# Half of an expert's second-layer weights in a freed stretch of x's region, two loads moved ahead of small copies, one dummy product left out

**Profile.** One profiled execution on the slowest core, in us unless ns is written; L12 is line 12 of the kernel. 1 busy time (PEld: TensorE's weight loads), 2 busy tenths in 40 slices (PEclk: granted clock), 3 DMA queues, 4 the chain that ended last, 5 costly groups with the idle time before them and its releaser, 6 DMA issues.

```text
span 318.1 us, 7838 instructions
## 1 busy us (share of the span) xinstructions
PE 307.5 (97%) x2987; PEld 219.9 (69%) x2987; DVE 211.8 (67%) x443; ACT 139.0 (44%) x293; POOL 65.4 (21%) x62
## 2 busy tenths in 40 slices
PE   7899999999999999999998999999999999999995
PEld 3577777777777885334234888778888888888883
DVE  3888988988889566621258877475566656566672
ACT  1466666766666642111137554343324232532431
POOL 0533433434335001000007964000000000000000
PEclk9999999999999999999999999999999999999999
DMA  7999999999999699999999000030003000300202
GB/s 221 394 386 344 351 365 411 371 383 387 373 397 323 251 396 372 374 363 415 420 415 419 32 2 0 1 132 2 0 0 134 0 0 0 135 1 0 99 2 74
DMA packets 18032, 69.56 MB, mean 219 GB/s; under 512 B 4176, under 2 KB 5712, under 8 KB 14416
## 3 DMA queue, kind: packets, MB, share of 16 engines
q1 hardware_dynamic: 18000, 69.14, 57.5%
HBM read 64.41 MB, written 4.46 MB: 216 GB/s over the span
## 4 chain that ended last, share of the span: by engine, by line
PE 76%; DMA 8%; DVE 7%; issue 4%; SPq 1%; ACT 1%; POOL 1%; DVEq 0%; ACTq 0%; POOLq 0%; PEldq 0%
PE ps L834 18%; PE ps L837 18%; DMA win<-moe_w_in 6%; PE ps L540 6%; PE ps L585 5%; PE ps L737 4%; PE ps L809 4%; DVE sc L1089 3%; PE ps L577 3%; PE ps L556 3%; PE ps L596 2%; PE ps L531 2%; PE ps L550 2%; DMA cst<-consts 2%; PE ps L571 2%
## 5 line engine op out<-in xcount | busy, mean ns | idle before, releaser
L837 PE MATMUL ps<-wlo,gg 128*128 128x512 f32 x204 | 80.5, 395 | 0.0
L834 PE MATMUL ps<-whi,gg 128*128 128x512 f32 x204 | 80.3, 393 | 0.0
L1293 DVE SCALAR_TENSOR_TENSOR nt<-uu,ps 128x512 f32<-128x512 f32 (+2 forms) x80 | 48.4, 607 | 47.5 <-ACT uu L996 47.1
L996 ACT ACTIVATE uu<-ps 128x512 f32<-128x512 f32 (+2 forms) x80 | 42.9, 538 | 83.5 <-PE ps L809 77.0
L447 POOL TENSOR_TENSOR sc<-sc,mx 128x640 f32<-128x640 f32 x32 | 40.1, 1253 | 54.0 <-DVE mx L1094 54.0
L1304 DVE TENSOR_TENSOR gg<-nt,ps 128x512 fp32r<-128x512 f32 (+2 forms) x80 | 47.9, 601 | 0.1
L834 PEld LDWEIGHTS ps<-whi,gg 128*128 128x128 f32 x204 | 38.4, 188 | 8.8
L837 PEld LDWEIGHTS ps<-wlo,gg 128*128 128x128 f32 x204 | 38.3, 188 | 8.0
L1089 DVE TENSOR_TENSOR sc<-ps,cst 128x640 f32<-128x640 f32 x32 | 26.2, 820 | 7.1 <-PE ps L540 3.7
L809 PE MATMUL ps<-cT,Pst 128*128 128x512 f32 (+2 forms) x80 | 28.9, 362 | 0.1
L585 PEld LDWEIGHTS ps<-vv,eT 128*64 128x64 f32 x512 | 18.7, 136 | 13.4 <-issue 11.0
(11 more groups left out here) (130 smaller groups left out, 381.1 us busy)
## 6 DMA issues: line engine op xcount, KB each, us to landing
w<-moe_w SPq DMA_DIRECT2D x11, 2048.0 KB, 11.0
vv<-v_t SPq DMA_DIRECT2D x8, 1170.0 KB, 7.5
w<-moe_w SPq DMA_DIRECT2D x16, 512.0 KB, 11.0
kT<-k_t SPq DMA_DIRECT2D x16, 416.0 KB, 5.9
out<-oo SPq DMA_DIRECT2D x17, 256.0 KB, 2.2
qT<-q_t SPq DMA_DIRECT2D x16, 256.0 KB, 7.4
win<-moe_w_in SPq DMA_DIRECT2D x4, 1024.0 KB, 18.1
wout<-moe_w_out SPq DMA_DIRECT2D x3, 1024.0 KB, 22.7
```

The costliest lines, as they stand in the source:

```text
L834: pe.matmul(o, g, hi, start=(c == 0), stop=False)
L837: mm = pe.matmul(o, g, lo, start=False, stop=(c == NC - 1))
L996: nc.scalar.activation(uu[c % 2][:, 0:width], cols(h_bank(i, c), width), ACT.Square, scale=(1.0 / 3) ** 0.5).then_inc(square_ready, 1)
L1293: nc.vector.scalar_tensor_tensor(out=nt[c % 2][:, 0:width], in0=uu[c % 2][:, 0:width], scalar=1.0, in1=cols(h_bank(i, c), width), op0=ALU. ...
```

**Starting point.**

| | before |
|---|---|
| median of 3 runs | 320.29 us (319.95 to 322.51) |
| the profiled execution | 319.94 us, its span 318.1 us |
| TensorE (PE) busy | 307.5 us, 97% of the span |
| VectorE (DVE), ScalarE (ACT), GpSimd (POOL) busy | 67%, 44%, 21% |
| DMA rate in the 40 slices of the span, slices 13 to 23, GB/s | 323 251 396 372 374 363 415 420 415 419 32 |
| HBM read | 64.41 MB |

**Reference program.**

```python
x = attention(q_l, k_l, v_l, q_g, k_g, v_g)    # 4 batches, 8 heads: 2304 tokens x 512
# soft mixture of 8 experts with 4 slots each
logits = x @ phi                               # 2304 x 32
d = softmax(logits, axis=0)
slot_input = (d.T @ x).reshape(8, 4, 512)
for e in range(8):
    h = np.maximum(slot_input[e] @ w1[e], 0.0) # w1[e]: 512 x 1024, 2 MB
    slot_out[e] = h @ w2[e]                    # w2[e]: 1024 x 512, 2 MB
x = softmax(logits, axis=1) @ slot_out.reshape(32, 512)
# feed forward, 2304 tokens
h = x @ w_in                                   # 512 x 2048, 4 MB
out = (h - np.tanh(h)) @ w_out                 # 2048 x 512, 4 MB
```

**Change tried.** Three tiles of `x`'s region are placed elsewhere (`slotT` on `xg`, `soT` on `phi_sb`, `hidT1` on the last 4 KB of the expert-7 slab). The 8 KB per partition that this frees take the first half (1 MB) of the second-layer weights of expert 4, which are loaded once the slot inputs are ready; their issues in the first two of the four later parts fall away. The loads of first-layer weights 4 and 5 are issued ahead of `spread_global(NB, 0)`. The last group of w_out waits for the end of the second layer, since it lies where `hidT1` now is. The dummy product behind the slot inputs is left out.

```diff
@@ -96,7 +96,9 @@
         slabC = [C0 + 4 * SLAB * n for n in range(7)]
         mask_at = at[0] + 4 * C_MASK
         cst = place("cst", [P, C_END], F32)
+        phi_at = at[0]
         phi_sb = place("phi_sb", [P, 4, 32], F32)
+        xg_at = at[0]
         xg = [place(f"xg{n}", [P, D], F32) for n in range(2)]
         warm = place("warm", [P, 2], F32)
         region = at[0]
@@ -152,12 +154,14 @@
         at[0] = X0
         cTh = place("cTh", [P, NT * P], F32R)
         cT = place("cT", [P, NT * P], F32R)
+        at[0] = X0 + 4 * SLAB
+        w2_front = place("w2_front", [P, 4, DM], F32)
         slots = place("slots", [P, DM], F32)
-        slotT = place("slotT", [P, 4, 32], F32)
+        slotT = place("slotT", [P, 4, 32], F32, xg_at)
         hid = place("hid", [P, FE], F32)
-        hidT = [place(f"hidT{n}", [P, 8, P], F32) for n in range(2)]
+        hidT = [place("hidT0", [P, 8, P], F32), place("hidT1", [P, 8, P], F32, slabB[3] + 4 * SLAB - 32 * P)]
         so = slots
-        soT = place("soT", [P, 4, 32], F32)
+        soT = place("soT", [P, 4, 32], F32, phi_at)
         front = place("front", [P, DM], F32, mask_at)
         xT_last = place("xT_last", [P, 4, P], F32, mask_at)
 
@@ -380,10 +384,11 @@
                 spread_global(i, 1)
 
             load_w1(sp, 3, w1_loaded, w1s[3][:])
-            spread_global(NB, 0)
             sp.wait_ge(scores_ready, U * (NB + 1))
             load_w1(sp, 4, w1_each_loaded[4], w1s[4][:])
+            sp.wait_ge(weighed_ready, U * NB + GQ[0] + 1)
             load_w1(sp, 5, w1_each_loaded[5], w1s[5][:])
+            spread_global(NB, 0)
             spread_global(NB, 1)
             load_w1(sp, 6, w1_each_loaded[6], w1s[6][:])
             for half in range(2):
@@ -392,11 +397,13 @@
                 sp.dma_start(w1s[7][:, c], w1[7, :, c]).then_inc(w1_each_loaded[7], 16)
             sp.wait_ge(front_in_ready, 1)
             load_w2(sp, 3, w2_loaded, w2s[3][:])
+            sp.wait_ge(slot_in_ready, 1)
+            sp.dma_start(w2_front[:], w2[4].rearrange("(p c) d -> p c d", c=8)[:, 0:4]).then_inc(w2_half_loaded[0], 16)
 
             for part in range(4):
                 c = slice(2 * part, 2 * part + 2)
                 sp.wait_ge(*((w1_part_used, part + 1) if part < 3 else (hidden_ready, 1)))
-                for e in range(4, NE):
+                for e in range(5 if part < 2 else 4, NE):
                     sp.dma_start(w2s[e][:, c], w2[e].rearrange("(p c) d -> p c d", c=8)[:, c]
                                  ).then_inc(w2_half_loaded[part // 2], 16)
 
@@ -408,6 +415,8 @@
                 load_win(n)
             sp.dma_start(wout[:, 0], w_out[:, 0]).then_inc(wout_first_loaded, 16)
             for first, last in ((1, 4), (4, 8), (8, 12), (12, NC)):
+                if last == NC:
+                    sp.wait_ge(slot_out_ready, 2)
                 sp.dma_start(wout[:, first:last], w_out[:, first:last]).then_inc(wout_loaded[first // 4], 16)
 
 
@@ -696,7 +705,6 @@
             slot_in(0, FRONT_BANK, *BLOCKS[0])
             slot_in(1, REST_BANK, *BLOCKS[1])
             pe.wait_ge(w1_loaded, 64)
-            stay_awake(1, 1, w1s[0][:, 0, :])
 
             def fold(src, src_ready, dst_banks, s):
 
@@ -751,6 +759,9 @@
                     mm = pe.transpose(cols(TURNED_BANK[g], P, P * c), hv[:, c, :], ident)
                 mm.then_inc(hiddenT_ready, 1)
 
+            def w2_rows(e, c):
+                return w2_front[:, c, :] if e == 4 and c < 4 else w2s[e][:, c, :]
+
             def second_layer(g, half):
 
                 if half == 0:
@@ -759,11 +770,11 @@
                 if g == 0:
                     pe.wait_ge(w2_loaded, 64)
                 else:
-                    pe.wait_ge(w2_half_loaded[half], 128)
+                    pe.wait_ge(w2_half_loaded[half], 128 if half else 112)
                 for c in range(4 * half, 4 * half + 4):
                     for j in range(4):
                         mm = pe.matmul(ps[32 * j:32 * j + 32, 5, :], hidT[g][:, c, 32 * j:32 * j + 32],
-                                       w2s[4 * g + j][:, c, :], start=(g == 0 and c == 0),
+                                       w2_rows(4 * g + j, c), start=(g == 0 and c == 0),
                                        stop=(g == 1 and c == 7))
                 if half:
                     mm.then_inc(slot_out_ready, 1)
```

**Predicted.** The loads were taken to set the end by 0.78 us only, beyond that TensorE's own chain. Gains of 0.78 us for the loads and 0.35 us for the dummy product, 1.1 us together, gave 319.1 us, range 318.2 to 320.6 us.

**Outcome.** New time over old: 0.9954, so close to no change.

The changed kernel takes 319.24 us (median of 21 runs, 318.54 to 323.62), the kernel before in its 21 runs 321.0 us. The ratio is 0.9954 with a 95% interval of 0.9933 to 0.9975: 1.5 us less, or 0.8 to 2.2 us. Ratios leave out slow runs, as the changed kernel's 323.62 us, so they are not the quotients of the medians.

What follows compares the result with a forecast made beforehand.

Steps and rivals of the forecast that it cites:

- What the loads cost TensorE: At the last quarter of w_in: TensorE idled 0.78 us for that load, so earlier loads pay 0.78 us.
- How much earlier w_in lands: Last quarter of w_in lands 1.5 to 2.5 us earlier, through earlier weights 4 and the 1 MB moved to near 128 us.
- the 2 us lead of weights 4 and 5: Load queue: weights 4 go out about 2 us before 105.00 us; part is lost, as weights 6 and 7 keep gates.
- The dummy product: Behind the slot inputs: without it the turning product starts near 128.8 us, not 129.14, gaining 0.35 us on TensorE's chain.
- The way to slower: Global rows behind 4 MB land after the last token tile's 120.48 us; TensorE waits about 2.5 us, kernel takes 321.7 us.

**Why the prediction was right, and which of its steps were not.**

Forecast were 319.1 us and a gain of 1.1 us, as a sum of 0.78 us for the loads and 0.35 us for the dummy product. Measured were 319.24 us and a gain of 1.5 us (0.8 to 2.2). In the profiles, counted from the end of the slot inputs to the first product with w_out, the stretch went from 43.40 to 42.47 us, 0.93 us less; another 0.1 us lies behind it.

That the time fits to 0.1 us is luck. The forecast started from the median of three runs of the kernel before, 320.29 us; the median of 21 runs is 321.0, and from there the same gain gives 319.9 us.

**The main cause is the 1 MB of expert 4 that is loaded early.** With it alone, the order of loads and the dummy product as before, the kernel ran at 0.9954 of the time before, like the whole change, and the stretch took 42.58 us. With everything but this load, the gain was gone (1.0014) and the stretch took 44.03 us. Before, the queue ran short between 132 and 136 us (317 and 305 GB/s, against 406 and 397 after), since the later second-layer loads could only be issued at 132 us; the early load fills this hole.

**What the loads cost TensorE: forecast 0.78 us, the idle time in front of the last quarter of w_in; measured 0.81 us, but not by that way.** The number is right by luck. With the dummy out and no wait for a load left, the stretch takes 42.40 us (with 2 MB less to load); 43.40 less 0.19 for the dummy, less 42.40, is 0.81. The idle row was only a part of the waits: the trace books 0.9 us in front of second-layer weight loads of TensorE and 2.2 us in front of those for w_in besides. Without them the last quarter's product comes 39.58 - 38.09 = 1.49 us earlier, 0.19 of it by the dummy. Some 0.5 us are given back at once, because the next product then waits 0.56 us for VectorE. That the two nearly cancel was not seen.

**How much earlier w_in lands: forecast 1.5 to 2.5 us, with "part" of the 2 us lead of weights 4 and 5 lost. This step failed.** The last quarter landed 38.62 us after the slot inputs instead of 39.54, 0.92 us earlier, and its product still waited 0.51 us for it, while TensorE's work before it was ready; the forecast had that wait at zero. The lead, which was 3.0 us, was lost as a whole and not in part: weights 6 were issued at 115.31 us, the queue had hardly any work left from 114 us on, and the rates of 114 to 118 us fell to 94 and 86 GB/s from 442 and 309. A lead of 1.2 MB was below zero 6 us later. With the old order put back, the kernel took 319.21 us against 319.24, the stretch 42.39 us, and no product waited for the last quarter. The size of the miss is less sure than the miss: with the same loads as in the changed kernel and only the dummy product put back, the last quarter's product did not wait either and began after 38.29 us, and the queue was 0.3 MB further 35 us after the slot inputs.

The row copies show what stands behind what in the queue. A copy of 8 KB issued at 103.96 us, behind 4 MB of weights, landed 11.0 us later; before, the copies of this set took 1.8 to 2.2 us. By the Trainium skill, "DMA: Bandwidth & Descriptors", section "Queues, rings and completion order", each DMA engine consumes a queue's descriptors in ring order. The trace agrees with it by these 11.0 us.

**The dummy product: forecast 0.35 us, measured 0.19 us.** The mechanism was right, the size was off. The forecast let the products that turn the slots start 0.08 us after VectorE's first half of the slots, which it put at 0.44 us. This half took 0.48 us, and without the dummy the turning products started 0.15 us behind it: 0.67 us after the end of the slot inputs, where they had started at 0.90. Of these 0.23 us the first expert product got 0.19 (1.60 us after the slot inputs instead of 1.79). With the dummy put back alone it was 1.79 us again.

**The way to slower: global rows landing too late. It did not happen here, and it is real.** The forecast let both sets of rows need some 10 us for that. The first set did (10.0 to 11.0 us), but it was issued at 104 us. The second, issued from 112.85 us on, when the weights ahead of it had nearly all been moved, took 2.6 to 3.2 us, and TensorE had no wait in front of the last token tile at 121.01 us. When weights 6 were issued ahead of the second rows too, these took 7.4 to 7.9 us, TensorE waited 1.30 us there and the kernel took 323.39 us.

Three things stay open. The median gained 0.4 us or more beyond what the two profiles show; the interval covers it, and the lowest of the 21 runs, 319.41 and 318.54 us, are 0.87 us apart. The kernel without the early load was 0.63 us slower in the stretch than the kernel before, though its queue had moved as many bytes; one profile does not tell whether this is the order of loads or chance. And of the time that the kernel with weights 6 ahead lost against the changed one, 3.5 us by the ratios, the wait of 1.30 us explains less than half.

**What to carry to other kernels.**

An earlier start of two loads brought nothing here, since the next gate then found the queue empty: in a queue with gated issues, look at each gate for how much is still queued there, and put work where it runs dry. An idle row in front of a product is not what an earlier load is worth; find the floor by a kernel that loads less, since the next wait may stand right behind. Small copies that a later stage needs must not be put behind megabytes in the same queue without a look at when they are wanted.

**What the runs showed of the hardware.**

In the changed kernel a 2 MB load was issued at 115.31 us into a queue that held little but row copies. It brought no traffic to speak of before 117.5 us (7 GB/s from 116 to 117 us, 0 from 117 to 117.5), and its issue took 1.74 us. The same load took 0.58 us to issue in the kernel before, into a queue with work in it. In full stretches, from 155 to 165 us, the queue moved 418 to 428 GB/s in the kernel before. The first 32 score products took 1.32 us in the profile of the kernel before and 1.54 to 2.36 us in the seven others, though all eight kernels are alike up to there. In one profile, that of the kernel without the early load, the granted clock was 0.89 from 8 to 16 us and 0.90 from 16 to 24, where it was 1.00 in all others, and there a group of score products that started at 28.97 us in the kernel before started at 32.41. So differences of up to 3.4 us arise in the first 30 us, before any of the changed work.
